# Decaying the recurrent state on ScalarE with a per-partition scale, in a kernel of linear attention and two MoE blocks

## The diff under test

The product of the state and its decay goes from VectorE to ScalarE, as four scaled copies a unit, one for each pair of heads, with a per-partition scale that is read straight out of `behind`. `own_half`, `decay` and the product that makes it are gone. The update is done in two instructions, each on 64 partitions and on the 48 columns of each pair that belong to that half's head, so that the state stays zero elsewhere. `behind` gets two buffers.

```diff
-            ("behind", [P, RUN], F32),
+            ("behind", [P, 2, RUN], F32),
...
-            g.memset(own_half[:], 1.0).then_inc(consts0, 1)
             g.memset(state[:], 0.0).then_inc(zeroed, 1)
...
-            g.affine_select(out=own_half[:, :, 0], in_=own_half[:, :, 0], compare_op=ALU.is_ge, fill=0.0,
-                            base=HALF - 1, pattern=[[0, NP]], channel_multiplier=-1).then_inc(consts, 1)
-            g.affine_select(out=own_half[:, :, 1], in_=own_half[:, :, 1], compare_op=ALU.is_ge, fill=0.0,
-                            base=-HALF, pattern=[[0, NP]], channel_multiplier=1).then_inc(consts, 1)
...
 def unit(i):                                    # ScalarE
...
                 s.copy(khn[:], ps_n[:, :]).then_inc(k_nat_in, 1)
+                carry_state(i)
+
+            def carry_state(i):
+
+                act.wait_ge(behind_made, i + 1)
+                wait(act, updated, 2 * (i - B + 1))
+                wait(act, y_made, i - 2)
+                for p in range(NP):
+                    last = s.activation(carried[:, i % 3, p, :], state[:, i % B, p, :], ACT.Copy,
+                                        scale=behind[:, i % 2, p * SEG:p * SEG + 1])
+                last.then_inc(decayed, 1)
...
 def prepare(i):                                 # VectorE
-                wait(dve, decay_made, i)
                 wait(dve, inverted, i)
 
-                d.tensor_tensor_scan(behind[:, RUN - 1::-1], a[:, RUN:0:-1], fresh[:, RUN:0:-1], 1.0, ALU.mult,
+                back = behind[:, i % 2, :]
+                wait(dve, decayed, i - 1)
+                d.tensor_tensor_scan(back[:, RUN - 1::-1], a[:, RUN:0:-1], fresh[:, RUN:0:-1], 1.0, ALU.mult,
                                      ALU.add).then_inc(behind_made, 1)
                 dve.wait_ge(behind_made, i + 1)
                 wait(dve, before_made, i)
-                total = segments(behind[:, :])[:, :, 0:1]
-                d.reciprocal(segments(seed[:, :])[:, :, 0:1], total).then_inc(inverted, 1)
-                wait(dve, decayed, i)
-                d.tensor_tensor(decay[:, :, :], total.to_broadcast([P, NP, 2]), own_half[:, :, :],
-                                ALU.mult).then_inc(decay_made, 1)
+                d.reciprocal(segments(seed[:, :])[:, :, 0:1], segments(back)[:, :, 0:1]).then_inc(inverted, 1)
...
-                dve.wait_ge(decay_made, i + 1)
-                wait(dve, updated, i - 2)
-                d.tensor_tensor(carried[:, i % 3, :, :].rearrange("p n (r e) -> p (n r) e", r=2),
-                                state[:, i % B, :, :].rearrange("p n (r e) -> p (n r) e", r=2),
-                                decay[:, :, :].rearrange("p n r -> p (n r)").unsqueeze(2).to_broadcast([P, H, D]),
-                                ALU.mult).then_inc(decayed, 1)
 
             def update(i):
                 dve.wait_ge(kv_made, i + 1)
                 dve.wait_ge(decayed, i + 1)
-                d.tensor_tensor(state[:, i % B, :, :].rearrange("p n e -> p (n e)"), ps_v[:, 0:NP * 2 * D],
-                                carried[:, i % 3, :, :].rearrange("p n e -> p (n e)"), ALU.add).then_inc(updated, 1)
+                for r in range(2):
+                    half, own = slice(r * HALF, (r + 1) * HALF), slice(r * D, (r + 1) * D)
+                    d.tensor_tensor(state[half, i % B, :, own],
+                                    ps_v[half, 0:NP * 2 * D].rearrange("p (n e) -> p n e", n=NP)[:, :, own],
+                                    carried[half, i % 3, :, own], ALU.add).then_inc(updated, 1)
```

More of the change, by code:

```diff
@@ L85, in build @@
         zero_row = at("zero_row", [P, DM], F32)
-        own_half = at("own_half", [P, NP, 2], F32)
         gates = at("gates", [P, KC, 2 * E], F32)
@@ L101, in build @@
         wp = at("wp", [P, 2, FC, DM], F32R, wp_at)
-        (qk_t, al_t, behind, before, fresh, seed, khat, qhat, khn, att, state, carried, whole_inv, decay, v_nat,
+        (qk_t, al_t, behind, before, fresh, seed, khat, qhat, khn, att, state, carried, whole_inv, v_nat,
          x_t) = region(
             nc.sbuf_usable_end,
-            ("qk_t", [P, QD, 2, NP, P], F32), ("al_t", [P, QD, RUN + 1], F32), ("behind", [P, RUN], F32),
+            ("qk_t", [P, QD, 2, NP, P], F32), ("al_t", [P, QD, RUN + 1], F32), ("behind", [P, 2, RUN], F32),
             ("before", [P, RUN], F32), ("fresh", [P, RUN + 1], F32), ("seed", [P, RUN], F32),
@@ L110, in build @@
             ("att", [P, 2, 2, NP, P], F32), ("state", [P, B, NP, 2 * D], F32), ("carried", [P, 3, NP, 2 * D], F32),
-            ("whole_inv", [P, NP], F32), ("decay", [P, NP, 2], F32), ("v_nat", [P, VD, H, D], F32),
+            ("whole_inv", [P, NP], F32), ("v_nat", [P, VD, H, D], F32),
             ("x_t", [P, KC, P], F32))
@@ L162, in build @@
         consts, consts0, pads, zeroed = sem("consts"), sem("consts0"), sem("pads"), sem("zeroed")
-        (behind_made, inverted, before_made, decay_made, k_scaled, q_scaled, k_nat, k_nat_in, scored, att_in, masked,
+        (behind_made, inverted, before_made, k_scaled, q_scaled, k_nat, k_nat_in, scored, att_in, masked,
          kv_made, decayed, updated, y_made, x_kept, x_turned, x_t_in, logits_made, logits_in) = [sem(n) for n in (
-             "behind_made inverted before_made decay_made k_scaled q_scaled k_nat k_nat_in scored att_in masked "
+             "behind_made inverted before_made k_scaled q_scaled k_nat k_nat_in scored att_in masked "
              "kv_made decayed updated y_made x_kept x_turned x_t_in logits_made logits_in").split()]
@@ L244, in _ @@
             g.memset(later[:], 1.0).then_inc(consts0, 1)
-            g.memset(own_half[:], 1.0).then_inc(consts0, 1)
             g.memset(state[:], 0.0).then_inc(zeroed, 1)
-            pool.wait_ge(consts0, 3)
+            pool.wait_ge(consts0, 2)
             g.affine_select(out=ident[:], in_=ident[:], compare_op=ALU.not_equal, fill=1.0, base=0,
@@ L420, in add_to_state @@
                 pe.wait_ge(v_in[i % VD], 16 * times(i, VD))
-                wait(pe, updated, i)
+                wait(pe, updated, 2 * i)
                 for p in range(NP):
@@ L433, in turn_tokens @@
                 last.then_inc(x_turned, 1)
-            pe.wait_ge(consts, 7)
+            pe.wait_ge(consts, 5)
             for i in range(U):
@@ L626, in _ @@
             act.wait_ge(zeroed, 3)
+            act.wait_ge(zeroed, 1)
             for i in range(U):
@@ L669, in _ @@
             s.activation(zsel[:], zsel[:], ACT.Exp, scale=-1.0).then_inc(exps, 1)
-            act.wait_ge(updated, U)
+            act.wait_ge(updated, 2 * U)
             act.wait_ge(logits_in, U)
@@ L784, in prepare @@
                 wait(dve, k_nat, i - 1)
-                d.tensor_tensor(segments(khat[:, i % 2, :]), qk_t[:, i % QD, 1, :, :], segments(behind[:, :])[:, :, 1:SEG],
+                d.tensor_tensor(segments(khat[:, i % 2, :]), qk_t[:, i % QD, 1, :, :], segments(back)[:, :, 1:SEG],
                                 ALU.mult).then_inc(k_scaled, 1)
@@ L814, in _ @@
             dve.wait_ge(zeroed, 2)
-            dve.wait_ge(consts, 7)
+            dve.wait_ge(consts, 5)
             prepare(0)
@@ L877, in _ @@
             turn(scan)
-            dve.wait_ge(consts0, 3 + E - 1)
+            dve.wait_ge(consts0, 2 + E - 1)
             turn(d.tensor_tensor(key[:].rearrange("p u e -> p (u e)").rearrange("p (e u) -> p e u", e=E),
```

## The program it belongs to

```python
def _attn_ref(q, k, v, alpha):          # (4, 8, 768, 48) each
    state = np.zeros((B, H, D, D))
    for t in range(S):
        state = alpha[:, :, t, :, None] * state + np.einsum('bhd,bhe->bhde', k[:, :, t], v[:, :, t])
        y[:, :, t] = np.einsum('bhd,bhde->bhe', q[:, :, t], state)

def reference(...):
    x = _attn_ref(...)                  # to (3072, 384)
    x = _moe_ref(x, ...)                # argmax expert: relu(x @ w1[e]) @ w2[e], gated
    return _moe2_ref(x, ...)            # ((x @ w1) * (x @ w2)) @ w3 @ w_out
```

## Where the time went without the edit

| | |
|---|---|
| time, median of 3 | 847.09 us (845.69 to 850.36) |
| time of the profiled execution | 847.13 us |
| its span | 845.4 us |
| mean granted TensorE clock | 0.979 |
| PE busy | 801.2 us (95%) |
| VectorE (DVE) busy | 341.4 us (40%) |
| ScalarE (ACT) busy | 227.5 us (27%) |
| GpSimd (POOL) busy | 273.6 us (32%) |

### Profiler output for the unedited kernel

How to read it: one execution, slowest core, us unless ns; L and a number is a source line. 1 busy time by engine, 2 the same in 40 slices (tenths; PEclk the granted TensorE clock), 3 DMA queues, 4 the chain that set the end, 5 groups by cost and what they waited for, 6 DMA issues and landing times.

```text
span 845.4 us, 13807 instructions
## 1 busy us (share of the span) xinstructions
PE 801.2 (95%) x4671; PEld 708.4 (84%) x4672; DVE 341.4 (40%) x550; ACT 227.5 (27%) x428; POOL 273.6 (32%) x201
## 2 busy tenths in 40 slices
PE   5999999886799999999999996799999999999998
PEld 4999999886699999999999995688888888888886
DVE  7899999572122222222222220331333313233130
ACT  2443343332122222222222221221222212223130
POOL 3366666247612534762626610210100101000000
PEclk9999999989799999999999998799999999999999
DMA  5777987656833748784947810210000101000000
GB/s 178 245 243 242 314 311 256 215 183 214 246 127 121 261 143 286 254 273 145 293 151 249 254 37 23 71 37 38 26 26 25 37 37 38 25 12 0 37 1 38
DMA packets 46513, 120.74 MB, mean 143 GB/s; under 512 B 4752, under 2 KB 19856, under 8 KB 46480
## 3 DMA queue, kind: packets, MB, share of 16 engines
q1 hardware_dynamic: 18000, 54.62, 20.1%
q0 software_dynamic: 13664, 39.33, 14.1%
q10 hardware_dynamic: 14816, 26.35, 9.2%
HBM read 68.57 MB, written 21.82 MB: 107 GB/s over the span
## 4 chain that ended last, share of the span: by engine, by line
PE 90%; POOL 3%; issue 3%; DVE 2%; DMA 1%; ACT 1%; POOLq 0%; ACTq 0%; DVEq 0%
PE bank L456 67%; PE bank L403 5%; PE bank L386 3%; PE bank L507 3%; PE bank L405 3%; PE bank L423 3%; POOL sorted_x L349 2%; PE bank L415 2%; PE bank L391 2%; PE bank L481 1%; PE bank L432 1%; PE bank L551 1%; DMA xd<-sorted_y,slot 0%; DMA sorted_x<-x_all,slot 0%; POOL xd L370 0%
## 5 line engine op out<-in xcount | busy, mean ns | idle before, releaser
L456 PE MATMUL bank<-xdt,wt 128*128 128x512 f32 x864 | 200.8, 393 | 1.5 <-DVE xdt L965 1.5
L456 PEld LDWEIGHTS bank<-xdt,wt 128*128 128x128 f32 x864 | 163.3, 190 | 36.2 <-issue 1.9
L456 PE MATMUL bank<-wt,ht_r 128*128 x744 | 139.1, 342 | 2.4 <-DVE ht_r L834 2.4
L456 PE MATMUL bank<-wt,xt_r 128*128 x558 | 136.8, 399 | 2.0 <-DVE xt_r L929 1.4
L456 PEld LDWEIGHTS bank<-wt,ht_r 128*128 128x128 f32 x744 | 130.1, 190 | 2.8 <-issue 2.6
L313 POOL TENSOR_TENSOR wt<-stage,wt 128x1536 fp32r<-128x1536 f32 x32 | 112.2, 3506 | 50.9 <-DMA wt<-stage 50.6
L456 PEld LDWEIGHTS bank<-wt,xt_r 128*128 128x128 f32 x558 | 103.5, 190 | 23.4 <-issue 2.6
L456 PE MATMUL bank<-c_r,wp 128*128 128x512 f32 x432 | 101.4, 395 | 0.0
L456 PEld LDWEIGHTS bank<-c_r,wp 128*128 128x128 f32 x432 | 81.4, 188 | 19.0
L834 DVE TENSOR_TENSOR ht_r<-bank,ht_r 128x512 fp32r<-128x512 f32 x62 | 40.0, 687 | 127.4 <-ACT ht_r L647 127.4
L370 POOL DMA_INDIRECT xd<-sorted_y,slot x24 | 24.4, 1015 | 201.1 <-PE bank L551 111.9
(11 more groups left out here) (109 smaller groups left out, 881.5 us busy)
## 6 DMA issues: line engine op xcount, KB each, us to landing
wt<-stage POOLq DMA_DIRECT2D x36, 768.0 KB, 6.1
stage<-in_stream SPq DMA_DIRECT2D x32, 768.0 KB, 5.0
qk_t<-in_qk SPq DMA_DIRECT2D x24, 512.0 KB, 5.7
al_t<-in_alpha SPq DMA_DIRECT2D x24, 258.5 KB, 3.3
sorted_x<-zero_row ACTq DMA_DIRECT2D x4, 1536.0 KB, 11.6
xn<-sorted_x ACTq DMA_DIRECT2D x31, 192.0 KB, 2.4
sorted_y<-yn ACTq DMA_DIRECT2D x31, 192.0 KB, 1.9
v_nat<-in_v SPq DMA_DIRECT2D x24, 192.0 KB, 3.0
```

Of the source, the lines that this page charges most:

```text
L456: last = t.matmul(dst, lhsT=left(l, c), rhs=right(r, c), start=c == 0 and (l, r) == (HI, HI), stop=c == blocks - 1 and l == LO)
```

## A guess before measuring

VectorE was taken to pace the first stage from unit 5 at 6.39 us, then PE at 6.22. 18 units times 0.17 is 3.1 us, so 847.1 - 3.1 = 844.0 us, range 841.3 to 846.5.

## On the chip

The edit hardly moved the run time (-0.37%).

The changed kernel takes 845.27 us (median of 20 runs, 843.58 to 846.54) against 847.43 us for the kernel before (median of 20, 845.49 to 851.87). The ratio of their mean times is 0.9963, interval 0.9953 to 0.9974, that is 3.1 us faster; by the medians it is 2.2 us. The two differ because five of the 20 runs before are above 850 us and none of the changed kernel's is above 847; without those five the means are 847.15 and 845.03 us, 2.1 us apart.

What follows compares the result with a forecast made beforehand.

Steps and rivals of the forecast that it cites:

- 3.1 us forecast for the steady units of the first stage: First stage, 18 units from unit 5 to 23: each gains 0.17 us, 3.1 us in all.
- VectorE paced the units from unit 5 on: First stage from unit 5: VectorE's qhat ends just before the scores that read it; units take 6.39 us each.
- PE's own pace, 6.22 us: First stage: PE's untouched work takes 6.22 us a unit and remains the limit once VectorE has slack.
- the step from 0.7 us less work to "VectorE then has slack": First stage: VectorE falls from 6.39 to about 5.7 us a unit, below PE's 6.22; only 0.17 is gained.
- The update in two halves: VectorE's state update of 0.55 us becomes two of half the elements, costing 0.1 to 0.2 us more in all.
- ScalarE's copies are hidden: Four scaled copies, 0.8 to 1.0 us a unit, fit ScalarE's 1.7 us idle before the copy to x_all.
- The strongest way to a slower kernel: Copies of 0.8 us each delay x_all some 0.7 us a unit, about 861 us; slower by over 0.5%: 0.07.
- 0.28 and 0.61 less 0.1 to 0.2: VectorE per unit: mask product 0.28 and state product 0.61 removed, two updates cost more; net 0.65 to 0.75 us.
- All that follows is not changed: After the first stage: routing, scatter and the rest start 3.1 us earlier and are otherwise unchanged.

## Review

### Why the prediction was right in its number and only partly in its reasons

Forecast was 844.0 us, 3.1 us less. Measured were 845.27 us; the kernel is 2.2 us faster by the medians, and 3.1 by the ratio of the means (0.9963). That the second figure equals the forecast is luck: of the 3.1 us forecast for the steady units of the first stage the traces show 1.3, and 1.85 us came from a cause that the forecast did not have.

**The main causes.** One: VectorE, which sets the pace of the recurrence's units from unit 5 on, needs 0.07 us less for each, 6.32 us where it was 6.39, which over 18 units is 1.3 us. Two: the removal of a 32-byte tile (`own_half`) from the allocation moved the big tensors behind it 64 bytes down, and the last product of the dense block (matmuls of c_r and wp) took 267.3 us from its first to its last matmul instead of 269.2, 1.85 us less. This was shown both ways: with 64 unused bytes put back the changed kernel's product took 269.2 us again (kernel 848.69 us, ratio 0.9997, 0.9971 to 1.0023), and with nothing but that tile moved elsewhere the kernel before had 267.3 us and gained 1.9 us as a whole (845.43 us, ratio 0.9977, 0.9954 to 0.9999). A third, small part is the start: the first scores begin at 7.79 instead of 8.07 us; that this is due to the fewer small instructions ahead of them is likely, but no run shows it. The three add up to 3.4 us, more than the medians show. Part of what the first stage gained was lost on the way: unit 23's scores start 2.35 us earlier in the changed kernel's profile than in the first one of the kernel before, the last product 1.9 us earlier (570.7 instead of 572.6 us), and against a second profile of the kernel before it is 1.9 and 1.0 us. Where it was lost was not taken apart.

**Right: that VectorE paced the units from unit 5 on, and that PE's own pace, 6.22 us, limits what a lighter VectorE can bring.** With the update made in one instruction on top of the change, VectorE got slack (0.84 us idle before its update) and the units came exactly 6.22 us apart.

**Wrong: the step from 0.7 us less work to "VectorE then has slack".** It was said that VectorE falls from 6.39 to about 5.7 us a unit and 0.17 us a unit is gained. It fell to 6.32. Of 0.71 us taken away 0.60 came back in three places (counted from start to start, one unit of each trace):

- The update in two halves: 0.47 us became 0.77. The prediction put this term at 0.1 to 0.2 us; it was 0.30. Each of the two works on half of the columns and half of the partitions, yet takes 351 ns against 546 for the whole. Halving the columns thus saved 195 of 546 ns; that the rest is a cost per instruction is an inference from these two sizes, and the columns of the halves also lie in runs of 48.
- khat (k scaled by the decays), untouched by the change: 0.60 us became 0.80. VectorE now reaches it 0.30 us after GpSimd begins its two masks, where it was 0.57 us. Without the masks khat took 0.69 us, and with the product back on VectorE, so that ScalarE has no such copies, it still took 0.84 on average, so GpSimd is the cause.
- Behind qhat (q scaled by the decays), also untouched: from its start to the next one 1.50 us became 1.60. Its own recorded time did not change (1.58 us). The small copy of the logits follows it now instead of the product; with the product back behind it, it was 1.51 again. Why the copy starts later no run shows.

The prediction took an instruction's duration beside GpSimd as a constant. It is a matter of which of the two comes first, and of how much the first has left. The Trainium skill (SBUF — State Buffer, "Who interferes with whom") says that a VectorE instruction with two SBUF inputs contends with a GpSimd instruction that reads SBUF, that the ports they share are an exclusive lock, and that issue order decides who blocks. The traces agree: khat takes 1.11 us where it starts with 0.57 us of GpSimd's first mask still to go (23.15 us, the mask at 23.08), 0.87 with 0.33 left, 0.83 with 0.28 left (the run with the product back on VectorE) and 0.68 with 0.06 left, against 0.69 without masks. When VectorE has the lead, GpSimd's mask pays instead: a mean of 1226 ns with the update in one instruction, against 852.

**Right: ScalarE's copies are hidden.** Four took 1.18 us a unit, more than the 0.8 to 1.0 estimated, and ScalarE's idle time before its copy to x_all shrank from 1.7 us a unit to 0.7. That idle time is still there, so they never delayed the copy. The strongest way to a slower kernel, copies of 0.8 us each, did not come about (0.38 each as recorded). Its sum doesn't hold as written: 3.2 us a unit against 1.7 idle makes a delay of 1.5, not of 0.7. Likewise 0.28 and 0.61 less 0.1 to 0.2 make 0.69 to 0.79 us a unit, not 0.65 to 0.75; neither changes the forecast.

**Missing: anything outside the first stage.** "All that follows is not changed" holds for the instructions, not for their addresses.

**Which half of the change paid.** With the product back on VectorE, and no mask but still two updates, the kernel took 851.4 us (ratio 1.0035) and its units 6.75. Moving the product to ScalarE is worth about 0.43 us a unit there; keeping the state zero by two updates saves the mask product (0.24 us) and costs 0.30, and with khat and the time behind the product, which took 0.15 and 0.10 us more, the units came out at 6.75 us against the 6.40 of the kernel before.

**What stays open.** Which operand's address matters for the last product: c_r moved by 64 bytes and wp did not, while xdt and wt, both moved by the same 64 bytes, kept the rate of their product. And when PE gets fast: the scores of unit 2 started at 22.30 and 21.82 us in two profiles of the kernel before and at 21.22 in the changed one, but at 23.78 in a profile with the gap that took 850.0 us, and at 25.37 in the one with the product back on VectorE that took 856.77 us. In the first of these the granted clock was 0.50, the 1.2 GHz level, from 16 to 24 us; before it fell PE had stood idle for 2 us, which it does in every profile. In the second PE's matmuls ran at half speed until about 26 us. Against the 21.22 us of the changed kernel they had lost 2.6 and 4.1 us by then. Whether the change alters how often PE gets fast so late no run shows, and so it stays open whether the 0.9 us between the two measured gains (3.1 and 2.2 us) belongs to the change.

### What to carry to other kernels

When two engines run almost without gaps, find each one's own period (here from units where the other had slack), and count a change from start to start. Replacing one instruction by two of half size may give back much of what was saved (0.30 of 0.71 us here), and VectorE's durations beside GpSimd change with their phase, also in untouched instructions.

A gain of a few tenths of a per cent that comes with a changed allocation should be measured once more with a gap of the removed size. Here the gap took back the 1.85 us of the last product, and moving the tile alone brought the kernel before 1.9 us, nearly the whole of what the change showed by the medians.

### What the runs showed of the hardware that was not expected

- The rate of an untouched product depended on where its tensors lay. With c_r, its moving operand, 64 bytes lower in each partition and wp where it was, matmuls of 128x512 fp32r took 16.64 us for 72 instead of 16.91 (231 against 235 ns each): their busy time was 99.9 us in the five profiles with the lower address and 101.4 or 101.5 in the three with the higher one. It is not the address of the moving operand as such: by the allocation in kernel.py xdt and wt moved by the same 64 bytes, and their product stayed at 200.5 to 201.2 us throughout. Which relation of the operands counts was not tested.
- How long khat, a VectorE product of two SBUF inputs, took beside GpSimd's mask went with what the mask had left when khat started: 0.57, 0.33, 0.28 and 0.06 us left gave 1.11, 0.87, 0.83 and 0.68 us. The first mask itself took 0.63 us in most of these units and 1.05 in the one with 0.28 left.
- An activation copy with a per-partition scale, 128x96 from SBUF to SBUF, took 383 ns as recorded, four in a row 1.18 us, that is 0.27 us from one to the next.
